# A routing step between attention and experts: tile-wise scan, coarser rounding, and a deeper queue of slot gathers

## The chip, the cores and the metric

The kernel runs on one core of one Trainium2 chip. The metric is the device time of one execution in microseconds. The kernel before takes 824.23 us (median of 3 runs, 823.07 to 826.52). The program is a single launch, and all of what follows happens inside it.

## The reference, cut to what matters

Three parts follow each other. Attention (4 batches, 8 heads, 576 tokens, head width 64) gives an x of 4 x 576 rows of 512 numbers. A mixture of 8 experts then sends every token to exactly one expert. A last block (matmul, relu, a 3-tap convolution along the tokens, sigmoid gate, matmul) makes the output. The change touches the routing of the mixture:

```python
logits = einsum('bsd,de->bse', x, w_gate)
local_gate = 1 / (1 + exp(-(x @ w_local)))
for b in range(B):
    prev_e = -1
    for s in range(S):
        fresh_e = argmax(logits[b, s])
        e = fresh_e if s == 0 or local_gate[b, s] < 0.5 else prev_e
        prev_e = e
        p = softmax(logits[b, s])
        out[b, s] = p[e] * (relu(x[b, s] @ w1[e]) @ w2[e])
```

So a token takes either its own best expert or that of the token before it. The expert of a token depends on a chain that runs along the whole sequence of a batch, and starts anew with each batch.

## The kernel before, in words

Each engine runs one list of instructions in a fixed order, and semaphores hold the engines together. Attention works through 16 pairs of heads. For each pair, the vector engine (DVE), the scalar engine (ACT), GpSimd (POOL) and TensorE (PE) have work that is interleaved by hand. Beside it, 6 of the 8 weight pieces of the first two experts are split by ACT (a high part, `high_part`, L800) and POOL (the rest, `low_part`, L810), because every expert matmul is made of three products of such parts. A ring holds the weights of two experts: `w1` and `w2` of one expert are two pieces each.

The routing lies between attention and experts, and nothing else runs on PE meanwhile. Its steps, with the lines of `before.py`:

- `scale_gates` (L559) writes the gate products of each pair of heads, and `add_heads` (L568) sums the 8 heads of a batch into `logit`.
- `vector_route` L920 to L926 makes one code per token (8 for expert 0 down to 1 for expert 7, and 0 where the token follows its predecessor). Tokens lie on partitions, and 20 columns are the tiles: 5 tiles a batch, of which the last has 64 tokens.
- PE turns the codes (L886) so that each of 4 batches is one row of 576. DVE scans each row (L933, L934) so that a 0 takes the code before it. PE turns it back (L890).
- L937 makes a one-hot of expert and token. PE counts it (L894, L895), and L943 to L957 compute for each token a place in the order by expert, its slot (place over 128) and its row in that slot. Each expert starts at a multiple of 128, so a slot of 128 rows belongs to one expert. There are 25 slots.
- L959 to L965 build a slot one-hot and a row one-hot per tile, and PE sums 40 products (L900) to find out which token goes to each row of each slot. L967 writes this to `token_of`.
- L970 to L980 make the numbers that PE and ACT read as registers, and L984 to L990 compute each token's weight. L992 copies the convolution's weights out of PSUM.

`finish` (L534, L551) writes attention's last piece of x for the store to `x_rows` in DRAM, and the SyncE queue (SP) stores it and then loads `w2` of expert 1.

POOL gathers the 25 slots from `x_rows` with indirect DMAs (L1001): 4 of them, then the low part of piece 2 of expert 1, 4 gathers, the low part of piece 3, the other 17 gathers, and after those the low parts of experts 2 to 7. `gather_slots` uses two semaphores in turn and waits before gather s until gather s-2 has landed.

PE works slot by slot: `turn_x(s+1)` (L1067), `output(s-1)` (L1099), `turn_h(s)` (L1110) and `hidden(s+1)` (L1086). `hidden` of the first slot of an expert waits until POOL has written the two low parts of that expert's `w1`. ACT loads the next expert's `w1` into the ring when the expert two before it has had its last `hidden`. On DVE `move_x`, `relu`, `move_h` and `move_y` take the values out of PSUM.

## Time and profile before

| | |
|---|---|
| median of 3 runs | 824.23 us (823.07 to 826.52) |
| the profiled execution's own time | 831.8 us |
| its span, first to last instruction | 830.1 us |
| mean granted TensorE clock | 0.955 of full speed |
| PE busy | 758.2 us (91%) |
| DVE busy | 454.5 us (55%) |
| POOL busy | 413.1 us (50%) |
| ACT busy | 285.3 us (34%) |
| from the last gate product (237.88) to the first expert matmul (263.15) | 25.3 us |

The times are those of one profiled execution, from its first instruction. The profiled execution was 7.6 us longer than the median of the runs. A busy engine is not one at its peak, and the idle time of an engine costs nothing unless a chain of waits leads through it to the end.

### The profile page before, as it was taken

The numbers are of one execution on the slowest core, as the hardware profiler recorded it, in microseconds if no ns is written. First come the engines' busy times: TensorE is split into PE (matmuls) and PEld (weight loads), VectorE is DVE, ScalarE is ACT, GpSimd is POOL, SyncE is SP. The second block draws the span as 40 slices with busy tenths as digits, with TensorE's granted clock in tenths as the row PEclk, the third lists the DMA queues.
The fourth block names the chain that finished last, engine by engine and source line by source line (L and its number), as shares of the span: only waits on it lengthen the run. The fifth ranks groups of instructions, "written<-read, shape, count | busy, mean of one in ns | idle before, by whom it ended". The sixth has DMA issues, their size and how long they took to land.

```text
span 830.1 us, 14798 instructions
## 1 busy us (share of the span) xinstructions
PE 758.2 (91%) x4920; PEld 632.1 (76%) x4920; DVE 454.5 (55%) x986; ACT 285.3 (34%) x574; POOL 413.1 (50%) x454
## 2 busy tenths in 40 slices
PE   4599999999965997999999999999497999999998
PEld 2378878778754786888888888887397988979786
DVE  4366767767655543444454354453369971946800
ACT  2368777766611012131111311100144432524401
POOL 6468988999704637654644574400534430312300
PEclk9889999999985998999999999999689899999999
DMA  7855785665332467333334544200311111010011
GB/s 178 271 134 160 207 235 138 166 174 141 90 96 91 135 218 264 114 127 127 114 129 141 199 138 150 82 26 26 107 37 42 28 56 39 1 39 13 13 51 51
DMA packets 97255, 94.42 MB, mean 114 GB/s; under 512 B 61709, under 2 KB 70949, under 8 KB 97189
## 3 DMA queue, kind: packets, MB, share of 16 engines
q1 hardware_dynamic: 80148, 48.17, 21.0%
q10 hardware_dynamic: 13568, 34.08, 11.7%
q0 software_dynamic: 3472, 11.28, 4.7%
q8 instruction: 44, 0.72, 0.4%
q14 instruction: 23, 0.18, 0.1%
HBM read 77.44 MB, written 16.06 MB: 113 GB/s over the span
## 4 chain that ended last, share of the span: by engine, by line
PE 68%; DVE 14%; DMA 7%; POOL 4%; issue 4%; ACT 2%; SPq 1%; POOLq 0%; DVEq 0%; ACTq 0%
PE row_bank L1099 14%; PE wide_bank L1086 14%; PE row_bank L1278 8%; PE score_ps L263 5%; DVE conv L1325 5%; PE turn_ps L291 5%; PE turn_ps L390 5%; DMA x_slots<-x_rows,token_of 4%; PE wide_bank L1266 4%; DVE conv L1323 3%; POOL ring L810 2%; PE wide_bank L1110 2%; PE score_ps L257 2%; PE turn_ps L372 2%; PE turn_ps L268 2%
## 5 line engine op out<-in xcount | busy, mean ns | idle before, releaser
L810 POOL TENSOR_TENSOR ring<-raw_w,ring 128x2048 fp32r<-128x2048 f32 x30 | 137.5, 4608 | 88.6 <-ACT ring L800 88.5
L1086 PE MATMUL wide_bank<-ring,xs_tr 128*128 x600 | 148.1, 404 | 7.2 <-POOL ring L810 4.7
L1099 PE MATMUL row_bank<-ring,h_tr 128*128 x600 | 145.0, 398 | 1.9 <-DVE h_tr L1157 1.9
L800 ACT ACTIVATE ring<-raw_w 128x2048 fp32r<-128x2048 f32 x36 | 67.2, 1905 | 230.7 <-DMA raw_w<-in_moe_w_dram 201.2
L1086 PEld LDWEIGHTS wide_bank<-ring,xs_tr 128*128 128x128 f32 x600 | 114.3, 194 | 31.8 <-issue 8.1
L1099 PEld LDWEIGHTS row_bank<-ring,h_tr 128*128 128x128 f32 x600 | 112.0, 190 | 25.4 <-issue 2.1
L1266 PE MATMUL wide_bank<-x_tr,ring 128*128 128x288 f32 x768 | 110.6, 304 | 1.3 <-DVE x_tr L1299 1.3
L1240 POOL TENSOR_TENSOR conv<-h_pad,conv 128x576 f32<-128x576 f32 x32 | 48.1, 1503 | 122.8 <-ACT conv L1350 122.7
L1266 PEld LDWEIGHTS wide_bank<-x_tr,ring 128*128 128x128 f32 x768 | 106.8, 195 | 2.1 <-DVE x_tr L1299 1.7
L1278 PE MATMUL row_bank<-ring,g_tr 128*128 128x512 f32 x432 | 100.9, 394 | 3.0 <-ACT out_sb L1382 3.0
L1278 PEld LDWEIGHTS row_bank<-ring,g_tr 128*128 128x128 f32 x432 | 81.9, 191 | 21.0 <-DVE g_tr L1306 4.1
L624 ACT ACTIVATE prob<-score,row_min 128x128 f32<-128x128 f32 (+2 forms) x144 | 83.4, 581 | 11.8 <-DVE row_min L491 10.1
L491 DVE CUSTOM_DVE_ANT_0 score<-score_ps,bias 128x128 f32<-128x128 f32 (+2 forms) x144 | 71.6, 514 | 17.3 <-POOL bias L207 8.1
L1143 DVE TENSOR_SCALAR h_sb<-wide_bank 128x512 f32<-128x512 f32 x50 | 34.6, 691 | 75.4 <-PE wide_bank L1086 75.4
L1162 DVE COPY y_sb<-row_bank 128x512 f32<-128x512 f32 x25 | 17.3, 693 | 104.2 <-PE row_bank L1099 104.2
L1325 DVE SCALAR_TENSOR_TENSOR conv<-h_pad,conv_col,conv 128x576 f32<-128x576 f32 x64 | 60.0, 937 | 2.3
L263 PE MATMUL score_ps<-k_tr,q_tr 64*128 64x128 f32 (+3 forms) x256 | 50.9, 497 | 6.2 <-DVE row_min L491 4.5
L1323 DVE TENSOR_SCALAR conv<-h_pad,conv_col 128x576 f32<-128x576 f32 x32 | 32.3, 1009 | 43.9 <-ACT h_pad L1367 43.0
L207 POOL TENSOR_SCALAR bias<-ncum_row,cum_col 128x128 f32<-128x128 f32 (+2 forms) x96 | 45.9, 478 | 19.6 <-DVE row_min L491 19.1
L1001 POOL DMA_INDIRECT x_slots<-x_rows,token_of x25 | 23.9, 955 | 61.1 <-DVE token_of L967 32.5
L291 PE MATMUL turn_ps<-identity,prob 128*128 128x128 f32 x320 | 51.8, 286 | 0.0
L1226 POOL DMA_INDIRECT y_tok<-y_sorted,place_i x20 | 20.3, 1016 | 57.5 <-DMA y_sorted<-y_sb 53.0
(179 smaller groups left out, 1039.2 us busy)
## 6 DMA issues: line engine op xcount, KB each, us to landing
raw_w<-in_moe_w_dram ACTq DMA_DIRECT2D x12, 2048.0 KB, 10.1
ncum_row<-cum_rows SPq DMA_DIRECT2D x16, 576.0 KB, 4.1
raw_w<-in_moe_w_dram SPq DMA_DIRECT2D x4, 2048.0 KB, 9.8
y_sorted<-y_sb SPq DMA_DIRECT2D x25, 256.0 KB
ncum_tail<-cum_rows SPq DMA_DIRECT2D x32, 144.0 KB, 4.4
out_dram<-out_sb ACTq DMA_DIRECT2D x18, 256.0 KB, 2.0
q_nat<-in_q_dram SPq DMA_DIRECT2D x32, 128.0 KB, 4.1
k_nat<-in_k_dram SPq DMA_DIRECT2D x32, 128.0 KB, 3.4
```

The costliest lines, as they stand in the source:

```text
L263: nc.tensor.matmul(out[:, hh, 0:(i + 1) * P], q_tr[u][at, i * P:(i + 1) * P], k_tr[u][at, 0:(i + 1) * P], start=True, stop=True).then_inc( ...
L291: last = nc.tensor.transpose(bank[:, at + j * P:at + (j + 1) * P], prob[unit(p, n) % 4][:, j * P:(j + 1) * P], identity[:, :])
L491: nc.vector.tensor_tensor_reduce(out=o, in0=a, in1=b, scale=1.0, scalar=3.0e38, op0=ALU.add, op1=ALU.min, accum_out=row_min[:, at % 4:at % ...
L624: nc.scalar.activation(prob[at % 4][:, 0:w], score[at % 3][:, 0:w], ACT.Exp, bias=row_min[:, at % 4:at % 4 + 1], scale=-1.0, accum_out=row ...
L800: nc.scalar.activation(high, whole, ACT.Copy).then_inc(high_ready, 1)
L810: nc.gpsimd.tensor_tensor(low, whole, high.bitcast(F32), ALU.subtract).then_inc(low_ready, 1)
L1086: last = nc.tensor.matmul(h_bank[:, half, :], xs_tr[:, a, kb, :], ring[:, bass.ds(n, 1), b, at:at + FH].rearrange("p a c -> p (a c)"), sta ...
L1099: last = nc.tensor.matmul(y_bank[:, :], h_tr[:, a, kb, :], ring[:, bass.ds(n, 1), 2 + b, kb * D:(kb + 1) * D].rearrange("p a c -> p (a c)" ...
L1266: last = nc.tensor.matmul(wide_bank[j % 2][:, half, 0:HALF], ring[:, 0, w, col:col + P], x2_tr[:, x, kb, at:at + HALF], start=kb == 0 and ...
L1278: last = nc.tensor.matmul(row_bank[outs % 2][:, :], g_tr[:, a, kb, lo:hi], ring[:, 0, 2 + w, kb * D:(kb + 1) * D], start=kb == 0 and (a, w ...
L1323: ins = V.tensor_scalar(c[:, :], h[:, 0:S], w, None, ALU.mult)
L1325: ins = V.scalar_tensor_tensor(c[:, :], h[:, k:k + S], w, c[:, :], ALU.mult, ALU.add)
```

## The change

The kernel after does the following:

- **Five gathers on their way.** `slot_loaded` has five semaphores, and gather s waits for gather s-5. POOL issues 2 gathers, the low part of piece 2, 1 gather, the low part of piece 3, and then the other 22.
- **Scan by tile with a carry.** The 20 tiles become 20 rows of 128 after one turn on PE. Each is scanned by itself; PE turns it back and also spreads the last element of each tile over all partitions; DVE scans those 20 ends into a `carry` and puts it in where the tile's own scan has still 0. The unused half of each batch's last tile gets codes above 8, and its rows of the row one-hot are set to 0 once, and no longer rewritten.
- **Places rounded to 128s.** With 1.5 x 2^30 as the rounding constant an addition rounds to a multiple of 128, which takes a multiplication out of two places (three instructions become two, and two become one). The row comes out negative and is compared with negative numbers; the token number is split into the partition and the tile's first token.
- **Heads added in two steps.** 6 of a batch's 8 heads are summed one pair of heads earlier, and the last two are added by two short instructions.
- **Order on DVE.** The two instructions of `finish` lie behind the scan and behind the one-hot, instead of both ahead of the scan. The token weights and the copy of the convolution's weights come behind `move_x(0)`; PE waits for that copy only at `output(0)`.

The diff without the declarations of tiles and semaphores:

```diff
@@ attention, vector_part: add_heads
+            b, at = p // PER_B, slice(p // PER_B * NT, (p // PER_B + 1) * NT)
+            if p % PER_B == PER_B - 2:
+                dve.wait_ge(part_ready, p + 1)
+                nc.vector.tensor_reduce(logit[:, at, :], gate_part[:, :, 0:H - 2, :].rearrange("p i h e -> p i e h"),
+                                        AX.X, ALU.add).then_inc(logit_part, 1)
             if p % PER_B == PER_B - 1:
-                nc.vector.tensor_reduce(logit[:, NT * b:NT * (b + 1), :], gate_part[:, :, :, :].rearrange("p i h e -> p i e h"),
-                                        AX.X, ALU.add).then_inc(logit_ready, 1)
+                dve.wait_ge(logit_part, 2 * b + 1)
+                nc.vector.tensor_tensor(logit[:, at, :], logit[:, at, :], gate_part[:, :, H - 2, :], ALU.add).then_inc(logit_part, 1)
+                dve.wait_ge(logit_part, 2 * b + 2)
+                nc.vector.tensor_tensor(logit[:, at, :], logit[:, at, :], gate_part[:, :, H - 1, :], ALU.add).then_inc(logit_ready, 1)
...
         scale_gates(PAIRS - 2)
+        add_heads(PAIRS - 2)
         move_tail_end(PAIRS - 1)
@@ mixture
-    ROUND = 1.5 * 2.0 ** 23
+    ROUND = 1.5 * 2 ** 30
...
+        nc.gpsimd.iota(back_i[:, :], [[-1, P]], base=0, channel_multiplier=0)
+        nc.gpsimd.iota(slot_at_i[:, :], [[P, SLOTS]], base=int(ROUND), channel_multiplier=0)
+        nc.gpsimd.iota(token_i[:, 0:1], [[1, 1]], base=0, channel_multiplier=1)
...
@@ tensor_route
-        for i in range(TB):
-            n = min(P, S - i * P)
-            last = nc.tensor.transpose(code_rows[:, i * P:i * P + n], by_batch[0:n, i, :], identity[0:n, 0:n])
+        nc.tensor.transpose(wide_bank[0][0:T, 0, 0:P], small["rank_code"][:, :], identity[:, :]).then_inc(code_turned, 1)
         pe.wait_ge(seq_ready, 1)
-        for i in range(TB):
-            last = nc.tensor.transpose(bank[0][:, i * B:(i + 1) * B], expert_seq[:, i * P:(i + 1) * P], identity[0:B, 0:B])
+        nc.tensor.matmul(bank[0][:, T:2 * T], expert_seq[:, P - 1:P].to_broadcast([T, P]), identity[0:T, 0:T], start=True, stop=True)
+        nc.tensor.transpose(bank[0][:, 0:T], expert_seq[:, :], identity[0:T, 0:T]).then_inc(expert_turned, 1)
@@ vector_route
-        V.memset(expert_seq[:, S:TB * P], 0.0)
-        finish()
+        V.memset(row_is[TAIL:P, :, :].rearrange("p (b i) c -> p b i c", i=TB)[:, :, TB - 1, :], 0.0)
+        V.memset(carry[:, 0:1], 0.0)
         then(V.tensor_scalar(keep[:, :], code_rows, 0.0, None, ALU.is_equal))
-        V.tensor_tensor_scan(expert_seq[:, 0:S], keep[:, :], code_rows, 0.0, ALU.mult, ALU.add).then_inc(seq_ready, 1)
+        V.tensor_tensor_scan(expert_seq[:, :], keep[:, :], code_rows, 0.0, ALU.mult, ALU.add).then_inc(seq_ready, 1)
+        finish[0]()
...
+        inner, ends = bank[0][:, 0:T], bank[0][:, T:2 * T]
+        then(V.tensor_scalar(carry_keep[:, :], ends, 0.0, None, ALU.is_equal))
+        then(V.tensor_tensor_scan(carry[:, 1:1 + T], carry_keep[:, :], ends, 0.0, ALU.mult, ALU.add))
+        then(V.scalar_tensor_tensor(expert[:, :], inner, 0.0, carry[:, 0:T], ALU.is_equal, ALU.mult))
+        then(V.tensor_tensor(expert[:, :], inner, expert[:, :], ALU.add))
+        V.tensor_tensor(oh[:, :, :], expert[:, :].unsqueeze(1).to_broadcast([P, E, T]),
+                        code[:, :].unsqueeze(2).to_broadcast([P, E, T]), ALU.is_equal).then_inc(onehot_ready, 1)
+        finish[1]()
...
-        then(V.tensor_scalar(tiles_of[:, :], upto[:, :, T - 1], 1.0, 1.0 / P, ALU.max, ALU.mult))
-        then(V.tensor_scalar(tiles_of[:, :], tiles_of[:, :], 0.5 - 0.5 / P, ROUND, ALU.add, ALU.add))
-        then(V.tensor_scalar(tiles_of[:, :], tiles_of[:, :], -ROUND, float(P), ALU.add, ALU.mult))
+        then(V.tensor_scalar(tiles_of[:, :], upto[:, :, T - 1], 1.0, (P - 1) / 2, ALU.max, ALU.add))
+        then(V.tensor_scalar(tiles_of[:, :], tiles_of[:, :], ROUND, -ROUND, ALU.add, ALU.add))
...
-        then(V.tensor_scalar(slot[:, :], place[:, :], 1.0 / P, 0.5 / P - 0.5, ALU.mult, ALU.add))
-        then(V.tensor_scalar(slot[:, :], slot[:, :], ROUND, -ROUND, ALU.add, ALU.add))
-        then(V.scalar_tensor_tensor(row[:, :], slot[:, :], -float(P), place[:, :], ALU.mult, ALU.add))
+        then(V.tensor_scalar(slot[:, :], place[:, :], -(P - 1) / 2, ROUND, ALU.add, ALU.add))
+        V.scalar_tensor_tensor(row[:, :], slot[:, :], -ROUND, place[:, :], ALU.add, ALU.subtract)
+        then(V.tensor_tensor(slot_is[:, :, :], slot_at[:, :].unsqueeze(1).to_broadcast([P, T, SLOTS]),
+                             slot[:, :].unsqueeze(2).to_broadcast([P, T, SLOTS]), ALU.is_equal))
-        V.tensor_tensor(slot_token[:, 0, :, :], slot_is[:, :, :], slots_across(token[:, 0, :]), ALU.mult)
+        V.tensor_scalar(slot_token[:, 0, :, :], slot_is[:, :, :], inside[:, :], None, ALU.mult)
...
@@ pool_route, pool_experts, gather_slots
-            above(pool, slot_loaded[s % 2], 16 * (s // 2))
+            above(pool, slot_loaded[s % SLOT_SEMS], 16 * (s // SLOT_SEMS))
-        gather_slots(pool, 0, 4)
+        gather_slots(pool, 0, 2)
         low_part(pool, 1, 1, 2)
-        gather_slots(pool, 4, 8)
+        gather_slots(pool, 2, 3)
         low_part(pool, 1, 1, 3)
-        gather_slots(pool, 8, SLOTS)
+        gather_slots(pool, 3, SLOTS)
@@ tensor_experts, vector_experts
+            if s == 0:
+                pe.wait_ge(conv_ready, 1)
...
-        pe.wait_ge(conv_ready, 1)
...
         move_x(0)
+        vector_weights(dve, then)
         relu(0)
```

## Rows read from the trace of the kernel before

**Rows 1.** The chain that ended last, 225 to 345: start us, us, engine and line.
```profile
238.17 0.80 DVE logit L568
...
240.74 1.22 PE wide_bank L886 x5
...
241.99 0.76 DVE keep L933
...
242.77 1.35 DVE expert_seq L934
...
244.17 0.70 PE bank L890 x5
...
251.31 0.59 DVE slot_token L963
...
255.49 0.20 DVE token_of L967
```

**Rows 2.** Timeline, PE: start us, us, line, count, idle before and its releaser.
```profile
260.36 1.08 PE L1067 MATMUL bank<-identity,x_slots 128*128 128x128 f32 x4 [4.68 <-DVE conv_col L992]
...
327.56 8.27 PE L1086 MATMUL wide_bank<-ring,xs_tr 128*128 x24 [4.66 <-POOL ring L810]
...
342.40 5.73 PE L1086 MATMUL wide_bank<-ring,xs_tr 128*128 x24
```

**Rows 3.** Windows: stretch, its us, busy of five engines, PE clock, DMA share, GB/s.
```profile
322.90:327.60 4.70, 0.04 (x2) 0.04 (x1) 2.35 (x4) 2.25 (x2) 4.70 (x3) 0.84 0.82 273
```

**Rows 4.** Timeline, POOL: the gathers and the low parts.
```profile
256.60 1.17 POOL L1001 DMA_INDIRECT x_slots<-x_rows,token_of  x1 [32.52 <-DVE token_of L967]
...
260.46 0.94 POOL L1001 DMA_INDIRECT x_slots<-x_rows,token_of  x1 [1.44 <-DMA x_slots<-x_rows,token_of]
...
278.37 0.96 POOL L1001 DMA_INDIRECT x_slots<-x_rows,token_of  x1 [0.16 <-issue]
...
297.37 0.94 POOL L1001 DMA_INDIRECT x_slots<-x_rows,token_of  x1 [3.03 <-DMA x_slots<-x_rows,token_of]
...
317.38 0.94 POOL L1001 DMA_INDIRECT x_slots<-x_rows,token_of  x1 [4.72 <-DMA x_slots<-x_rows,token_of]
```

**Rows 5.** Timeline, DVE, of the routing and the end of attention.
```profile
233.66 0.28 DVE L507 COPY tail_end_tr<-turn_ps 64x128 f32<-64x128 f32 x1
...
240.60 0.32 DVE L927 TENSOR_TENSOR shifted<-logit,top 128x160 f32<-128x160 f32 x1
240.87 0.11 DVE L928 MEMSET expert_seq<- 4x64 f32 x1
240.91 0.62 DVE L534 TENSOR_TENSOR x_nat<-turn_ps,row_inv 128x512 f32<-128x512 f32 x1
...
246.21 0.49 DVE L943 TENSOR_TENSOR_SCAN upto<-tile_keep,wide_bank 128x160 f32<-128x160 f32 x1 [0.99 <-PE wide_bank L894]
...
251.82 3.34 DVE L965 TENSOR_SCALAR row_is<-index,row 128x128 bf16<-128x128 bf16 x20
```

**Rows 6.** Timeline, PE, end of the routing: one short transpose.
```profile
255.38 0.30 PE L904 MATMUL row_bank<-identity,conv_nat 24*128 24x24 f32 x1
```

**Rows 7.** Timeline, the later gathers of the last block, issued without a wait.
```profile
590.69 0.95 POOL L1226 DMA_INDIRECT y_tok<-y_sorted,place_i  x1 [0.30 <-issue]
```

**Rows 8.** Timeline: load and use of expert 1's w2; use of expert 2's w1.
```profile
242.60 0.51 SPq L789 DMA_DIRECT2D raw_w<-in_moe_w_dram  x1
252.39 3.71 ACT L800 ACTIVATE ring<-raw_w 128x2048 fp32r<-128x2048 f32 x2 [11.10 <-DMA raw_w<-in_moe_w_dram]
...
302.15 3.72 ACT L800 ACTIVATE ring<-raw_w 128x2048 fp32r<-128x2048 f32 x2 [46.05 <-DMA raw_w<-in_moe_w_dram]
```

**Rows 9.** A DVE instruction beside one of POOL, last block.
```profile
619.00 1.43 POOL L1240 TENSOR_TENSOR conv<-h_pad,conv 128x576 f32<-128x576 f32 x1 [0.78 <-ACT conv L1350]
619.39 1.32 DVE L1293 TENSOR_SCALAR y_tok<-y_tok,weight 128x512 f32<-128x512 f32 x1
```

**Rows 10.** The source view of L1293: duration in ns, min/median/max.
```profile
L1293 DVE TENSOR_SCALAR y_tok<-y_tok,weight x20: 468/484/1711, 591.4 to 717.6; 128x512 f32<-128x512 f32 x16, 64x512 f32<-64x512 f32 x4
```

More of the change, by code:

```diff
@@ L749, in mixture @@
     x_slots = sb("x_slots", [P, SLOTS, D], where=region)
+    exps = sb("exps", [P, T, E], where=region)
+    oh, picked = (sb(n, [P, E, T], where=region) for n in ("onehot", "picked"))
+    mass, chosen = (sb(n, [P, T], where=region) for n in ("mass", "chosen"))
     route = ExitStack()
-    small = {n: sb(n, [P, T], where=route) for n in ("top", "flag", "rank_code", "mass", "chosen", "place", "slot", "row")}
-    by_token = {n: sb(n, [P, T, E], where=route) for n in ("is_top", "shifted", "exps")}
-    by_expert = {n: sb(n, [P, E, T], where=route) for n in ("onehot", "upto", "where_to", "picked")}
+    small = {n: sb(n, [P, T], where=route) for n in ("top", "flag", "rank_code", "place", "slot", "row")}
+    by_token = {n: sb(n, [P, T, E], where=route) for n in ("is_top", "shifted")}
+    by_expert = {n: sb(n, [P, E, T], where=route) for n in ("upto", "where_to")}
     per_e = {n: sb(n, [P, E], where=route) for n in ("tiles_of", "tiles_upto", "base")}
-    keep = sb("keep", [B, S], where=route)
-    expert_seq = sb("expert_seq", [B, TB * P], where=route)
+    keep = sb("keep", [T, P], where=route)
+    expert_seq = sb("expert_seq", [T, P], where=route)
+    carry_keep, expert = (sb(n, [P, T], where=route) for n in ("carry_keep", "expert"))
+    carry = sb("carry", [P, 1 + T], where=route)
     slot_is = sb("slot_is", [P, T, SLOTS], BF16, where=route)
@@ L778, in mixture @@
     conv_turned, conv_ready = sem("conv_turned"), sem("conv_ready")
-    slot_loaded = [sem(f"slot_loaded{n}") for n in range(2)]
+    SLOT_SEMS = 5
+    slot_loaded = [sem(f"slot_loaded{n}") for n in range(SLOT_SEMS)]
     def last_batch(t):
@@ L880, in tensor_route @@
+        nc.vector.tensor_copy(tile_token[:, :], token_i[:, 1:1 + T])
+        nc.vector.tensor_copy(back[:, :], back_i[:, :])
+        nc.vector.tensor_copy(slot_at[:, :], slot_at_i[:, :])
+        nc.vector.memset(first[TAIL:P, :].rearrange("p (b i) -> p b i", i=TB)[:, :, TB - 1], 2.0 * E).then_inc(tokens_ready, 1)
     def tensor_route(pe):
-        by_batch = small["rank_code"][:, :].rearrange("p (b i) -> p i b", i=TB)
-        code_rows = wide_bank[0][0:B, :, :].rearrange("p a c -> p (a c)")
@@ L988, in vector_route, with scalar_route, vector_weights @@
+    def scalar_route(act):
+        act.wait_ge(shifted_ready, 1)
+        nc.scalar.activation(exps[:, :, :], by_token["shifted"][:, :, :], ACT.Exp).then_inc(exps_ready, 1)
+    def vector_weights(dve, then):
+        V = nc.vector
+        then(V.tensor_reduce(mass[:, :], exps[:, :, :], AX.X, ALU.add))
+        then(V.tensor_scalar(mass[:, :], mass[:, :], 1e-9, None, ALU.add))
+        then(V.reciprocal(mass[:, :], mass[:, :]))
         then(V.tensor_tensor(picked[:, :, :], oh[:, :, :], exps[:, :, :].rearrange("p t e -> p e t"), ALU.mult))
-        then(V.tensor_reduce(small["chosen"][:, :], picked[:, :, :].rearrange("p e t -> p t e"), AX.X, ALU.add))
@@ L990, in vector_route @@
-        then(V.tensor_tensor(weight[:, :], small["chosen"][:, :], small["mass"][:, :], ALU.mult))
+        then(V.tensor_reduce(chosen[:, :], picked[:, :, :].rearrange("p e t -> p t e"), AX.X, ALU.add))
+        then(V.tensor_tensor(weight[:, :], chosen[:, :], mass[:, :], ALU.mult))
         dve.wait_ge(conv_turned, 1)
         V.tensor_copy(conv_col[:, :], row_bank[0][:, 0:K * KF]).then_inc(conv_ready, 1)
-    def scalar_route(act):
-        act.wait_ge(shifted_ready, 1)
-        nc.scalar.activation(by_token["exps"][:, :, :], by_token["shifted"][:, :, :], ACT.Exp).then_inc(exps_ready, 1)
@@ L1126, in tensor_experts, with vector_experts @@
         output(SLOTS - 1)
-    def vector_experts(dve):
+    def vector_experts(dve, then):
         V = nc.vector
@@ L1442, in _ @@
             finish = att[3](dve, mix["vector"][0])
-            mix["vector"][1](dve, finish)
-            mix["vector"][2](dve)
+            then = mix["vector"][1](dve, finish)
+            mix["vector"][2](dve, then)
             mix["vector"][3](dve)
```

69 lines of the change are left out of this document (29 added, 40 removed).

## The prediction

> **What bounds the kernel now.** I read the page first: PE is busy for 91% of the span, so a change that PE does not wait for is worth nothing. Then I read the chain of waits from 225 to 345, because the change lies there. Up to 255.7 the chain is almost only DVE, with short pieces of PE between [rows 1]: each instruction of the routing waits for the one before it, and what it takes is paid in full. PE then starts the first slot at 260.36 [rows 2], when two things end together. The copy of the convolution's weights ended at 260.26, by the releaser in that row. The first gather was issued at 256.60, and the third, which waits for its landing, started at 260.46 [rows 4]; the wait ends some 0.26 before the start, so the landing was at 260.20. Third, I read the chain and PE's timeline after that: from 261 to 327 the chain goes through POOL and its gathers and not through PE, although PE works without a pause. It does so because of one pause later on. Before the first `hidden` of expert 2 (327.56) PE sat idle for 4.66 and waited for POOL's low parts, and that `hidden` took 8.27 where the next took 5.73 [rows 2]. In the pause the mean granted clock was 0.84 [rows 3]: TensorE was taken from 2.4 to 1.2 GHz and had to win its clock back. So the pause costs 4.66 + (8.27 - 5.73) = 7.2. POOL was late because its last gather was issued at 317.38 [rows 4], and the two low parts (4.5 each) follow only then. ACT had had the high parts ready from 304 on [rows 8].
>
> So there are two places: the routing, and the pause at 323. After 342 PE has no pause up to the last slot, and what starts ACT's loads there is PE's own progress, which moves along.
>
> **The routing, step by step** (negative is time saved; most short DVE instructions step by 0.21, as `token_of` does with 0.20 [rows 1]).
>
> - Heads: the sum of 8 heads takes 0.80 [rows 1]; two short instructions of 45 elements take 2 x 0.23: -0.34. The sum of 6 heads (at most 0.8) lies in DVE's idle time after 233.7. It pushes the copy of the tail, done at 233.94 [rows 5], to 234.6, and PE uses it at 235.1. In three earlier batches 0.6 is added in one pair and 0.35 taken from the next; the 0.80 that stands there now did not lengthen its pair, so I count 0, and at most 3 x 0.3 = +0.9.
> - Codes turned and DVE freed: five transposes take 1.22, and `keep` starts at 241.99, 1.29 after the codes [rows 1]. One transpose is 0.30 [rows 6]. DVE now has, in place of `finish`, a memset of 512 bf16 elements and a tiny one behind `shifted`, which ends at 240.92 [rows 5]. The trace shows no such memset: at least 0.11 as L928 [rows 5], at most 0.6 as 500 elements of a product, L963 [rows 1]. I take 0.25, nearer to the memset: `keep` starts 0.55 after the codes: -0.74 (bounds -0.9 and -0.35).
> - `keep` on 128 in place of 576 columns: 0.30, as the copy of 128 columns from PSUM (0.28 [rows 5]), for 0.76: -0.46.
> - The scan: 576 columns take 1.35 [rows 1], 160 take 0.49 [rows 5]; along this line 128 take 0.43: -0.92.
> - Turned back: 0.70 and hand-overs, 0.77 in all [rows 1]. A transpose and a small product of 20 columns lie between 0.3 and 0.7, and beside them DVE runs the large half of `finish` (0.62 [rows 5]); 0.66: -0.11. The small half hides behind the counts on PE.
> - The carry: four short instructions: +0.86.
> - Rounding: one instruction fewer for the tiles (-0.21) and one for the slots, and the row no longer waited for (-0.32).
> - The first token product: 0.59 now as a product of two tiles. As a bf16 instruction with one scalar per partition its nearest row is L965: 128 columns step by 3.34/20 = 0.17 [rows 5]. So 500 columns lie between 0.17 and 0.59; I take 0.30: -0.29.
>
> The sum is -2.53 for `token_of`, -2.6 for PE, because the landing of gather 0 (3.6 after its issue) is 0.1 below what held PE before. With the memset, carry and products at their bounds it lies between -1.5 and -3.1.
>
> **What the order costs.** The large half of `finish` comes 0.8 later and the small half some 2.2, so SP stores x later and issues the load of expert 1's `w2` at 244.5 in place of 242.60. It takes 9.8 into use [rows 8], so it lands at 254.3. Gather 0 is issued at 254.1 and its data follow about 1 later, so they just miss each other. If the load is late, gather 0 shares the DMA engines; under later weight loads POOL waited 3.03 and 4.72 for a landing [rows 4], where it waited 1.44 for the first, without one. I count 0, and at most +2.3. The weights now stand ahead of `relu(0)` on DVE: 2.2 of work from 260.4 on, and `relu(0)` is not wanted before 265.9, the half of `hidden(0)`. PE wants its result at 268.9. So it costs 0; without the cover it would be 2.2. POOL's three more constants at the start (0.8) lie in an idle time of 6.2 before it gets its first data.
>
> One thing stands against moving the weights. In the last block a DVE instruction beside one of POOL took 1.32, where its median is 0.48, and it ended 0.28 after POOL's did [rows 9, 10]. The weights would now run beside low parts of 4.6. Blocked once, they end at about 267.2, and `relu(0)` still ends in time; blocked at the worst place they cost PE some 0.4. I leave this at 0 and keep 0.4 for the range. The Trainium skill, "SBUF — State Buffer", section "Who interferes with whom", says why: VectorE in a two-port mode, or with two SBUF inputs, and GpSimd take one shared pair of ports in turn, each for a whole instruction. The trace agrees by the row above. By this rule the slots' other DVE work, which reads PSUM, would not hold up the denser gathers.
>
> **The pause.** With five on their way a gather costs POOL its own 0.95 and 0.30 between: the later gathers of the last block run at that step of 1.25 [rows 7]. Now POOL's steps are: gathers 0 and 1 at 254.1 and 255.4; the low part of piece 2 as soon as ACT has its high part (load 254.3 + 1.9 = 256.2), to 261.1; gather 2; the low part of piece 3 to 266.8; 22 gathers x 1.25 = 27.5 to 294.4. Gather 2 lands by 265, and PE wants it at 276. Then POOL is free. Expert 2's `w1` is in use at 302.15 now [rows 8] and 2.6 earlier then, as PE's progress starts its load; its low parts run from 301.5 to 310.6. PE wants them at 320.3 (327.56 - 4.66 - 2.6, [rows 2]). The cover is 9.7, so the pause is gone with its slow `hidden`: -7.2. Next in line are the low parts of expert 2's `w2`, from 320.6 to 329.9, wanted at about 338.5, and of expert 3's `w1`, to about 340, wanted some 5 later. PE has no pause there.
>
> **The sum.** -2.6 - 7.2 = -9.8 against the profiled execution (831.8, its span 830.1), so 822.0 for the profile of after. It was 7.6 above the median of the runs shown, 824.23; the same difference off that median gives 814.4.
>
> **The rivals.**
>
> - *Only the routing gains.* The pause stays, or was never so long outside the profiled execution: it hangs on landings of gathers, and the runs shown are 7.6 shorter than the profiled one. For it: the last gather waited 4.72 for a landing [rows 4], while a weight load was on its way, and in the pause the DMA engines were 82% busy [rows 3]. Against it: 22 gathers may take 2.0 each before PE is late, (320.3 - 9.2 - 266.9) / 22, and their own step is 1.25. The time: 824.2 - 2.6 = 821.6.
> - *The first gather collides.* The load of `w2` lands after 255 and slot 0 comes 2.3 later. For it: the load and the gather are now 0.2 apart, not 4. The time: 824.2 - 0.3 - 7.2 = 816.7.
> - *The DMA engines set the pace* (slower than before). 22 gathers now stand behind the second low part, not 17, and if their pace is that of the transfers and not of the waits, nothing is won by a deeper queue. From 297.37 to 317.38 seven steps took 2.86 each [rows 4]. At that pace the 22 would end at 266.9 + 62.9 = 329.8, and `hidden` of expert 2 would start at 339.0 in place of 320.3: a pause of 18.7 and 2.5 for the clock, less the 7.2 of today and the 2.6: +11.4, 835.6. It is slower than before from a pace of 2.34 on, where POOL ends at 318.35 as it does now. Against it: 16 steps from 278.37 took 2.44 each with only two on their way, each landing 3.6 or more after its issue, so half a landing and a hand-over explain them.
>
> **How the numbers follow.** The forecast has 0.77, only the routing 0.12, the collision 0.07, the DMA pace 0.04. The range takes in the first three: its low end is the routing at -3.2 (813.8), less 1.2, the distance of the fastest of the three runs from their median; its high end is the second case, 822.0. The likeliest case alone reaches from 812.6 to 816.8 (routing at -1.5, attention +0.9, the ports +0.4). A change within 0.5% (820.1 to 828.3, about what can be told from none) holds the second case and the edge of the slow one: 0.12; slower 0.03; faster 0.85.
>
> **What would show it.** `token_of` should start at about 253.0, gather 0 at 254.1 and the first `hidden` at 260.6; the gathers should step by 1.25 after the second low part and end before 300; no idle time before the sixth `hidden`, and all but the first 5.7 long. The prediction is wrong if the gathers step by over 2, if gather 0 takes over 4.5 to land, or if the pause of 4.66 comes back before a later expert.

## The result, and the profile after

| | before | after |
|---|---|---|
| median | 825.09 us (4 runs, 823.07 to 826.52) | 843.33 us (4 runs, 840.34 to 844.86) |
| profiled execution, span | 831.8, 830.1 | 842.74, 841.0 |
| mean granted clock | 0.955 | 0.953 |

The ratio is 1.0217 (95% interval 1.0172 to 1.0261): the kernel became 2.2% slower, where I had forecast 814.4 and given slower a chance of 0.03.

I read the changed kernel in the same order as the one before. First the routing, from the chain that ended last (start us, us, engine and line), which answers to [rows 1]:

```profile
238.74 0.26 DVE gate_part L559
...
241.51 0.11 issue
241.62 0.27 DVE row_is L943
241.92 0.28 DVE keep L948
...
242.23 0.42 DVE expert_seq L949
...
242.69 0.61 PE bank L904 x2
...
254.04 0.20 DVE token_of L986
...
255.14 3.56 DMA x_slots<-x_rows,token_of
```

The routing did what it should. From the last gate product to `token_of` it took 254.04 - 238.74 = 15.30, before 255.49 - 237.88 = 17.61: a gain of 2.31. (The gate product itself came 0.86 later, in attention, where DVE and PE have the same work but for one sum of six heads. It is not a measured cost: over the profiles of the kernel before and its variants in this study the same product started anywhere from 235.07 to 238.02, over those of the kernel after from 236.47 to 239.18. The group means are some 1.2 apart, and I did not find out whether that is the cost of the split sum, for which I had kept at most 0.9.)

Then PE's timeline (start us, us, line, count, idle time before and what ended it). It answers to [rows 2]:

```profile
261.63 8.21 PE L1106 MATMUL wide_bank<-ring,xs_tr 128*128 x24 [1.71 <-DVE xs_tr L1158]
...
272.13 5.87 PE L1106 MATMUL wide_bank<-ring,xs_tr 128*128 x24 [0.85 <-DVE xs_tr L1158]
...
286.50 0.70 PE L1121 MATMUL row_bank<-ring,h_tr 128*128 x2 [0.93 <-issue]
289.29 0.37 PE L1132 MATMUL wide_bank<-identity,h_sb 128*128 128x128 f32 x1 [2.08 <-issue]
...
293.52 0.37 PE L1132 MATMUL wide_bank<-identity,h_sb 128*128 128x128 f32 x1 [2.43 <-issue]
296.34 0.37 PE L1132 MATMUL wide_bank<-identity,h_sb 128*128 128x128 f32 x1 [2.45 <-issue]
...
300.91 7.45 PE L1106 MATMUL wide_bank<-ring,xs_tr 128*128 x24 [0.86 <-DVE xs_tr L1158]
...
315.03 5.84 PE L1106 MATMUL wide_bank<-ring,xs_tr 128*128 x24
...
327.54 5.84 PE L1106 MATMUL wide_bank<-ring,xs_tr 128*128 x24
```

The loss is plain here. The third `hidden` starts 28.8 after the second, where a slot takes 12.3 to 12.5. Between them PE executes eight transposes of `turn_h`, which take 1.0 elsewhere, in the ten microseconds from 289.3. What ended the idle time is "issue": the profile shows no semaphore that PE waited for. In the trace's own list of instructions, single instructions of PE's sequencer (the part that reads the instruction stream and hands work to the array), a change of a register or a wait that is already satisfied, take 0.70 each, the first at 277.94. I call this the trickle. The sixth `hidden` (starts at 340.05), ahead of which the kernel before had its idle stretch, has none, as I had forecast.

PE is not the only engine that is held. DVE's timeline in the same stretch (`remote` marks a signal whose sender the profile did not find):

```profile
294.96 0.69 DVE L1164 TENSOR_SCALAR h_sb<-wide_bank 128x512 f32<-128x512 f32 x1 [18.93 <-remote]
299.29 0.69 DVE L1156 CAST xs_tr<-bank 128x512 fp32r<-128x512 f32 x1 [3.64 <-remote]
```

The second `relu` piece of slot 1 needs the matmul that the trace has ended at 278.00, and starts 16.96 after it, 0.02 after the increment of its semaphore is recorded (294.93). `move_x` for slot 2 starts 20.85 after its last transpose (278.43); in the kernel before these two distances are 0.04 and 0.21. The third `hidden` waits for this `move_x`. So PE's slow instructions are only one part of the picture: DVE acted late too. The recorded increment points to a late signal from PE, but the list of semaphore updates has gaps in dense stretches, so that a late DVE is not ruled out.

The windows (stretch, its us, busy of PE, PE's weight loads, DVE, ACT and POOL with counts, PE clock, DMA share, GB/s) show this stretch, which ends with the gathers:

```profile
282.00:290.00 8.00, 3.43 (x10) 1.90 (x11) 0.00 (x0) 0.00 (x0) 6.17 (x7) 0.83 0.66 202
290.00:300.00 10.00, 2.34 (x7) 1.05 (x6) 1.38 (x2) 0.00 (x0) 3.98 (x5) 0.50 0.74 159
300.00:315.00 15.00, 14.14 (x60) 11.42 (x60) 6.82 (x11) 0.00 (x0) 0.00 (x0) 0.85 0.39 143
```

PE worked 2.34 of 10 us, and so the granted clock fell to 0.50, the lower of its two levels (1.2 GHz). The `hidden` behind it takes 7.45.

POOL's timeline answers to [rows 4]:

```profile
263.25 4.57 POOL L828 TENSOR_TENSOR ring<-raw_w,ring 128x2048 fp32r<-128x2048 f32 x1
267.98 0.96 POOL L1022 DMA_INDIRECT x_slots<-x_rows,token_of  x1 [0.16 <-issue]
269.24 0.94 POOL L1022 DMA_INDIRECT x_slots<-x_rows,token_of  x1 [0.30 <-issue]
...
294.25 0.95 POOL L1022 DMA_INDIRECT x_slots<-x_rows,token_of  x1 [0.30 <-issue]
318.63 9.16 POOL L828 TENSOR_TENSOR ring<-raw_w,ring 128x2048 fp32r<-128x2048 f32 x2 [23.43 <-ACT ring L818]
```

The gathers step by 1.25 and end at 295.2, as forecast. PE's first slow instruction comes 10 us into this dense row, the full trickle after 14, and PE recovers when the last gather has landed (its last packet ends at 299.6).

Where the 10.9 between the two profiled spans are, by the start of each `hidden`:

| part | after - before, us |
|---|---|
| first gather issued at 255.14, before at 256.60 | -1.5 |
| from the second `hidden` to the third (28.78, before 12.29) | +16.5 |
| from the third to the fourth (14.12, clock) | +1.8 |
| the idle stretch and its slow `hidden` (two steps of 17.19 and 14.84, now 12.51 each) | -7.0 |
| 19 more slots at 12.51 in place of 12.29 | +4.1 |
| the rest: first slot +0.1, last output -1.2, last block -1.9 | -3.0 |

What follows the last `output` took between 242.5 and 245.2 over all kernels of this study, so the -1.9 of the last block says nothing. Two things are to be explained: the trickle (+18.3), and a slot period 0.22 longer, in every slot.

### The profile page after: what moved, and what is told of

Its sections match the earlier page's. It is cut to its first block, busy times and chain, and to the rows that moved or that the text cites. A ratio compares the mean times of both kernels' runs of the same rounds, so it can differ in the third digit from the quotient of the medians.

```text
span 841.0 us, 14806 instructions
## 1 busy us (share of the span) xinstructions
PE 760.4 (90%) x4914; PEld 627.9 (75%) x4914; DVE 463.6 (55%) x998; ACT 285.6 (34%) x574; POOL 413.0 (49%) x457
## 3 DMA queue, kind: packets, MB, share of 16 engines
q1 hardware_dynamic: 80148, 48.17, 20.9%
## 4 chain that ended last, share of the span: by engine, by line
PE 73%; DVE 14%; issue 3%; another core or an unknown queue 3%; DMA 3%; ACT 1%; POOL 1%; SPq 1%; POOLq 0%; DVEq 0%; ACTq 0%
PE wide_bank L1106 17%; PE row_bank L1121 16%; PE row_bank L1300 8%; PE score_ps L263 5%; DVE conv L1347 5%; PE turn_ps L291 5%; PE turn_ps L390 5%; PE wide_bank L1288 4%; DVE conv L1345 3%; PE wide_bank L1132 2%; PE score_ps L257 2%; PE turn_ps L372 2%; PE turn_ps L268 2%; DVE g_tr L1328 2%
## 5 line engine op out<-in xcount | busy, mean ns | idle before, releaser
L1106 PE MATMUL wide_bank<-ring,xs_tr 128*128 x600 | 150.1, 406 | 3.4 <-DVE xs_tr L1158 3.4
L1121 PE MATMUL row_bank<-ring,h_tr 128*128 x600 | 147.0, 399 | 4.1 <-issue 2.2
L1300 PE MATMUL row_bank<-ring,g_tr 128*128 128x512 f32 x432 | 99.2, 390 | 2.9 <-ACT out_sb L1404 2.9
L1183 DVE COPY y_sb<-row_bank 128x512 f32<-128x512 f32 x25 | 17.3, 691 | 101.1 <-PE row_bank L1121 101.1
L207 POOL TENSOR_SCALAR bias<-ncum_row,cum_col 128x128 f32<-128x128 f32 (+2 forms) x96 | 45.9, 478 | 18.2 <-DVE row_min L491 17.7
L207 POOL TENSOR_SCALAR bias<-ncum_diag,cum_col 128x128 f32<-128x128 f32 x128 | 47.2, 372 | 3.4 <-POOL ncum_diag_tail L217 2.6
L214 POOL TENSOR_TENSOR ncum_diag<-ncum_row,mask 128x1024 f32<-128x1024 f32 x16 | 37.8, 2366 | 20.8 <-DMA ncum_tail<-cum_rows 20.7
```

The source lines that it names most:

```text
L207: return nc.gpsimd.tensor_scalar(out, row, col, 1.0, ALU.add, ALU.mult)
L1106: last = nc.tensor.matmul(h_bank[:, half, :], xs_tr[:, a, kb, :], ring[:, bass.ds(n, 1), b, at:at + FH].rearrange("p a c -> p (a c)"), sta ...
L1121: last = nc.tensor.matmul(y_bank[:, :], h_tr[:, a, kb, :], ring[:, bass.ds(n, 1), 2 + b, kb * D:(kb + 1) * D].rearrange("p a c -> p (a c)" ...
L1300: last = nc.tensor.matmul(row_bank[outs % 2][:, :], g_tr[:, a, kb, lo:hi], ring[:, 0, 2 + w, kb * D:(kb + 1) * D], start=kb == 0 and (a, w ...
```

## The experiments

**Which part makes PE trickle?** Theory: the density of the gathers, which five semaphores allow. Rivals: something else in the change, or where its tiles stand.

```diff
-    SLOT_SEMS = 5          (kernel after)
+    SLOT_SEMS = 2
```

> The changed kernel with two gathers on their way in place of five (the order of gathers and low parts on GpSimd stays as changed). Theory A (the dense gathers starve TensorE's dispatch): the trickle of TensorE between 282 and 299 goes, the gathers step by 1.6 to 2.4 us, and the time falls from 843 to about 826 to 830; what remains above 825 is the slower slots. Rival B (the trickle comes from something else in the change, the placement of tiles or the instruction stream): TensorE still trickles, 840 to 845.

Measured: 827.0 against 826.49, ratio 1.0029 (0.9996 to 1.0062). No trickle; the gathers step by 1.3 to 2.4, and some by 3 to 6. The slot period, from one `hidden` to the next, stays 12.51. So five semaphores alone cost 843.3 - 827.0 = 16.3 us (15.5 by the two ratios, each against the kernel before as it ran beside it), and all the rest of the change together shows no gain.

```diff
-    slot_loaded = [sem(f"slot_loaded{n}") for n in range(2)]          (kernel before)
+    slot_loaded = [sem(f"slot_loaded{n}") for n in range(5)]
```

(with the waits of POOL and PE by `s % 5`)

> The kernel before with five gathers on their way and nothing else changed; its gathers and low parts keep their order (4, low part, 4, low part, 17). Theory A: the last 17 run back to back and TensorE trickles during them: 12 to 17 us more, 835 to 842. Rival B: no trickle; the pause of 4.7 before the first hidden of expert 2 goes too, 817 to 825.

Measured: 834.83, ratio 1.0108 (1.0049 to 1.0168), at the lower edge of what I expected. Its gathers step by 1.25 and PE trickles here too, one slot later:

```profile
289.92 0.39 PE L1086 MATMUL wide_bank<-ring,xs_tr 128*128 x1 [2.02 <-issue]
292.03 0.37 PE L1067 MATMUL bank<-identity,x_slots 128*128 128x128 f32 x1 [1.72 <-issue]
294.82 0.37 PE L1067 MATMUL bank<-identity,x_slots 128*128 128x128 f32 x1 [2.42 <-issue]
```

Its dense row has 17 gathers and not 22, and it costs 13.5 (a step of 25.8 for 12.3). Its slot period is 12.29. So the cause of the trickle is the deeper queue, and the cause of the longer period lies elsewhere. SP's sequencer shows the same: a branch of 702 ns and a register operation of 701 ns at 291 to 293.

**Bytes, density, or the number on their way?**

```diff
-            pool.indirect_dma_start(out=x_slots[:, s, :], out_offset=None, in_=x_rows,
+            short = x_rows.rearrange("n (a c) -> (n a) c", a=8)
+            pool.indirect_dma_start(out=x_slots[:, s, 0:D if s < 3 else D // 8], out_offset=None, in_=x_rows if s < 3 else short,
...
-                                           x_slots[:, s, kb * P:(kb + 1) * P], identity[:, :])
+                                           x_slots[:, min(s, 2), kb * P:(kb + 1) * P], identity[:, :])
```

> Leaves the computation: from slot 3 on a gather brings 256 bytes a row instead of 2 KB (128 descriptors as before), and the experts of those slots read slot 2's tokens. Theory A (it is the instruction stream of GpSimd's indirect transfers, one each 1.25 us, that starves the other sequencers, whatever they carry): gathers still 1.25 us apart, PE still trickles at about 0.70 us an instruction from some 14 us after the dense run begins, time 838 to 845. Theory B (it is the bytes: 22 transfers of 256 KB on the DMA engines that also carry instructions): the trickle is gone, hidden(2) starts about 29 us after the first gather, time 825 to 831. In both the slot period stays 12.5.

Measured: 841.82, ratio 1.023 (1.0175 to 1.0284). In its windows the DMA engines are busy for 0.18 and 0.37, and PE starves all the same:

```profile
282.00:290.00 8.00, 1.51 (x4) 0.51 (x3) 0.00 (x0) 0.00 (x0) 6.17 (x7) 0.65 0.18 26
290.00:300.00 10.00, 3.23 (x9) 2.00 (x9) 3.73 (x6) 0.00 (x0) 2.33 (x3) 0.50 0.37 13
```

26 GB/s in place of 202, and the same loss. It is not the transfers' bandwidth. Each gather still has 128 rows; no run has fewer rows at the same step, so whether the rows or the gathers count is not shown.

Next, five semaphores and three memsets of a spare 128 x 384 tile on POOL between gathers (each behind the one before):

```
if s > 3:
    for n in range(3):
        above(pool, filled, 3 * (s - 4) + n)
        nc.gpsimd.memset(filler[:, :], 0.0).then_inc(filled, 1)
```

> Five semaphores as in the change, but three small memsets of GpSimd stand ahead of each gather from slot 4 on, so that a gather goes every 2.2 to 2.6 us. If the density of the gathers is the cause: no trickle, hidden(2) some 29 us after the first gather, 825 to 830. If it is the number of semaphores or transfers in flight at once (five allowed): the trickle stays and the time is 838 or more. Slot period 12.5 either way.

Measured: 835.02, ratio 1.013 (1.0079 to 1.018), steps of 2.49, and no trickle: hidden(2) came 29.4 after the first gather. The time missed my range for another reason. The gathers now ended late, and with them the low parts of expert 2: its `hidden` came 20.9 after the last, and the next 14.4 later. That is the idle stretch of [rows 2], grown.

```diff
-                for n in range(3):
+                for n in range(1):
```

> Five semaphores, one small memset of GpSimd between gathers, which should put them 1.65 us apart: between the 1.25 us with which PE trickled and the 1.8 us mean of two semaphores with which it did not. If the load grows without bound above what the queues can take, and this is above it, hidden(2) comes 33 to 45 us after the first gather; if 1.65 us is below it, about 29 us and 826 to 830.

Measured: 824.12 (one run), below the 826 to 830 of my second case, with no trickle. The gathers step by 1.55 and not by 1.65, and this is enough. POOL's timeline and the windows:

```profile
268.89 0.95 POOL L1028 DMA_INDIRECT x_slots<-x_rows,token_of  x1 [0.16 <-issue]
269.84 0.44 POOL L1026 MEMSET filler<- 128x384 f32 x1
270.44 0.95 POOL L1028 DMA_INDIRECT x_slots<-x_rows,token_of  x1 [0.16 <-issue]
```
```profile
282.00:290.00 8.00, 8.00 (x43) 6.60 (x42) 4.30 (x7) 0.00 (x0) 7.18 (x11) 1.00 0.68 199
290.00:300.00 10.00, 10.00 (x49) 8.14 (x48) 5.23 (x9) 0.00 (x0) 7.75 (x13) 1.00 0.94 322
```

PE is full, beside as much DMA traffic as the trickling kernel had, or more. Still five may be on their way, and some four were. An estimate from the packets of the gathers' queue, 80 to a gather and taken in order: in the middle of the dense row of the kernel after, a gather's last packet ended some 3.3 after its issue, so 3.3 / 1.25 = 2.6 were on their way; in e15, for the gathers issued from 289 to 297, it ended 6 to 7 after, about four at 1.55. The opposite case, the kernel after with three semaphores:

```diff
-    SLOT_SEMS = 5
+    SLOT_SEMS = 3
```

> The kernel after with three semaphores. A gather lands some 2.9 to 3.3 us after its issue, so three on their way go at 1.25 us or little more: if density is all that counts, PE trickles nearly as with five, hidden(2) later than 40 us after the first gather and 838 or more; if the number on their way counts by itself, hidden(2) at 29 to 35 us and below 832.

Measured: 841.52 (one run), and the trickle is there, as in my first case, though hidden(2) came earlier than I had it: 38.2 after the first gather, and hidden(3) 56.2 after it. Its 22 gathers take (296.40 - 268.35) / 21 = 1.34 each:

```profile
268.35 0.96 POOL L1022 DMA_INDIRECT x_slots<-x_rows,token_of  x1 [0.16 <-issue]
...
296.40 0.94 POOL L1022 DMA_INDIRECT x_slots<-x_rows,token_of  x1 [0.67 <-DMA x_slots<-x_rows,token_of]
```

So neither the number of semaphores nor that on their way counts by itself; the rate does, with a bound between one gather in 1.34 and one in 1.55 us, from one run at each end. And the length of the row does:

```diff
+            if s in (11, 19):
+                for n in range(20):
+                    above(pool, filled, 20 * (s // 19) + n)
+                    nc.gpsimd.memset(filler[:, :], 0.0).then_inc(filled, 1)
```

> Five semaphores, and GpSimd pauses for 20 memsets (about 8 us) ahead of gathers 11 and 19: dense rows of at most eight gathers (10 us), where PE began to trickle some 14 us into the dense row. If the trickle needs a long dense row, it is gone, hidden(2) some 29 us after the first gather, and the time 825 to 831. If a share of it comes with every dense gather, hidden(2) comes 35 to 45 us after the first gather.

Measured: 828.75 (one run). With rows of at most eight gathers at 1.25 and 10.6 between, hidden(2) came 28.6 after the first gather and PE's steps stay at 12.5. A beginning of the same is there: several `relu` and `move_x` start 1.7 to 2.6 after the matmul that they wait for, and not 0.2 or less, but PE did not have to wait for them. (Its idle stretch before expert 2 is 2.39.) What fills up in a long dense row is not seen in any view. The profile's chain calls it "another core or an unknown queue". It is not the loading of PE's instructions, by what the profile counts. The Trainium skill, "Runtime: NRT & Kernel Launch", section "Instruction fetch mechanics", says that a sequencer fetches the next block of 16 KiB of instructions while it executes the current one. The trace agrees: blocks of this size come once per 230 to 306 of PE's instructions. The DMA view of the kernel after has no such packet from 276 to 300, only the gathers (queue, packets, MB, share of 16 engines):

```profile
q0 software_dynamic: 1379, 4.50, 70.9%
```

The next block came at 303.4, 268 PE instructions after the last, which is on time. In e16 a block did come inside the slow stretch, at 295.67, and took 0.94, as elsewhere (0.88 to 1.46). The mechanism stays open. So does one rival: every execution on record carries a span and a granted clock, so all were recorded in some form, and no run shows whether PE trickles when nothing is recorded.

**Why is a slot 0.22 longer?** A step from one expert matmul to the next takes 233.3 ns in place of 228.2 in `hidden` and 228.6 in `output`. First guess: the new tiles shifted everything by 32 bytes against multiples of 64.

```diff
+    sb("align_pad", [P, 8])          ahead of `gates`, in the kernel after (e2) and before (e4)
```

> The changed kernel with 32 bytes of padding ahead of its tiles, so that ring, slots and xs_tr start at multiples of 64 bytes again as in the kernel before. Theory A: the trickle stays (it depends on the gathers), and if the placement is what lengthens the slots, a slot takes 12.29 again in place of 12.51: 843 less 4.8, about 838. Rival B (placement causes the trickle too): trickle gone, 821 to 826. If placement matters for neither: 843 and 12.51.

> The kernel before with 32 bytes of padding, so that its tiles start 32 bytes off multiples of 64, as in the changed kernel. If placement is what lengthens the slots: 12.51 for each in place of 12.29, 825 plus 5, about 830. If it does not matter: 825 and 12.29.

Measured: after with 32 bytes more, 842.02 and still 12.51; before with 32 bytes more, 826.36 and still 12.29. Not that: the padding stood ahead of ring and tiles alike. Second guess: TensorE's instruction stream, from which the change took seven transposes.

```
for n in range(7):
    nc.tensor.transpose(wide_bank[0][0:T, 0, 0:P], rank_code, identity)
```

> The kernel after with seven repeated transposes in the routing's TensorE part, so that every later TensorE instruction stands at the same place of its stream as in the kernel before (the change had taken seven out). If the place in the stream sets the step of the expert matmuls, the slot period goes from 12.51 back to 12.29 and the time from 843 to about 838 to 840; if not, 12.51 and 843 to 845. The trickle under the gathers stays in both.

Measured: 846.1, ratio 1.0268 (1.0223 to 1.0314), and 12.51. Not that either. Third: the distance between the ring and `xs_tr` (`h_tr` stands a fixed 8,192 bytes behind `xs_tr`). The change had moved `exps`, `onehot`, `picked`, `mass` and `chosen` out of the routing's own region, so this distance grew from 182,272 to 184,384 bytes.

```
sb("region_pad", [P, 528], where=region)     # e7; 16 in e9, 512 in e10
```

> The kernel before with 2,112 unused bytes a partition ahead of the routing's tiles, so that xs_tr and h_tr stand as far from the weights' ring as in the kernel after. If that placement sets the matmul step of 233 instead of 229 ns, the slot period becomes 12.5 and the time 829 to 832; if not, 12.29 and 825 to 827.

Measured: 826.82, ratio 1.0015 (0.9977 to 1.0053), and the period is 12.51. The period follows the placement. The time did not follow it in full: with slower slots PE comes later to expert 2, and what exceeded a slot there was 13.2 - 12.5 = 0.7, in the kernel before 17.2 - 12.3 = 4.9.

> The kernel before with 64 unused bytes ahead of the routing's tiles: xs_tr and h_tr stand 64 bytes further from the weights' ring, at 182,336 bytes in place of 182,272 (89 times 2,048). If the step of the expert matmuls depends on where the turned tile stands within 2,048 bytes against the weights that are read with it, the slot period goes from 12.29 to 12.51. If it is some other property of the kernel of run e7 (how far up in memory the tiles stand), it stays 12.29.

> The same with 2,048 unused bytes, nearly the 2,112 of run e7: the distance is again a multiple of 2,048. By relative place: slot period 12.29. By height in memory: 12.51, as with 2,112.

Measured, one run each: with 64 bytes 824.01 and a period of 12.51, with 2,048 bytes 824.79 and 12.29. The periods decide here; single times cannot. Two `hidden` of e9 and two of e10 from PE's timeline (start us, us):

```profile
396.58 5.84 PE L1087 MATMUL wide_bank<-ring,xs_tr 128*128 x24
409.09 5.84 PE L1087 MATMUL wide_bank<-ring,xs_tr 128*128 x24
```
```profile
398.93 5.73 PE L1087 MATMUL wide_bank<-ring,xs_tr 128*128 x24
411.22 5.73 PE L1087 MATMUL wide_bank<-ring,xs_tr 128*128 x24
```

Distances of 182,272 and 184,320 bytes (89 and 90 times 2,048) are fast, 182,336 and 184,384 slow. What counts is how the stationary tile stands against the moving one; only the remainders 0 and 64 were tried, so the true unit may be smaller than 2,048. In the kernel after, `mass` went ahead of the ring (96 bytes) and 32 bytes of padding behind it, with two semaphores:

```diff
+    mass = sb("mass", [P, T])
-    mass, chosen = (sb(n, [P, T], where=region) for n in ("mass", "chosen"))
+    chosen = sb("chosen", [P, T], where=region)
+    sb("region_pad", [P, 8], where=region)
-    SLOT_SEMS = 5
+    SLOT_SEMS = 2
```

> The kernel after with two semaphores (run e1), one small tile put ahead of the ring and 32 bytes of padding, so that xs_tr stands 184,320 bytes from the ring, 90 times 2,048, where the kernel after has 184,384. If the relative place sets the step: slot period 12.29, no trickle, first gather still at about 255, time 820 to 823, ratio below 1. If not: 12.51 and 825 to 828.

Measured: 822.51, ratio 0.9982 (0.9941 to 1.0023), period 12.25. The period obeyed. It also rules out that the address of `xs_tr` by itself counts: against the kernel after without its five moved tiles, `xs_tr` stands 32 + 2,112 bytes further in e2 and 96 + 2,048 in e11, the same 2,144, and e2 is slow and e11 fast. Against e1 the ratio fell by 0.0047, some 3.9 us (the two intervals overlap). That is less than 24 x 0.26 = 6.2, because the idle stretch came back at the shorter period (steps of 17.3 and 14.5).

**Is the idle stretch the low parts behind the gathers?**

```
gather_slots(pool, 3, 18)      # from 8 in the kernel before
low_part(pool, 2, 0, 0); low_part(pool, 2, 0, 1)
gather_slots(pool, 18, 21)
low_part(pool, 2, 0, 2); low_part(pool, 2, 0, 3)
gather_slots(pool, 21, SLOTS)
...                            # then the low parts of the experts from 3 on
```

> The kernel of run e11 (two semaphores, tiles placed), and GpSimd cuts the low parts of the third expert's first matrix between gathers 17 and 18 and those of its second between 20 and 21, in place of behind the last gather. If the idle stretch ahead of the sixth hidden and the slow `hidden` behind it come from those low parts standing behind the gathers: that step goes from 17.3 to 12.3 us and the next from 14.5 to 12.3, the time from 822.5 to 815 to 818. If PE waits there for the turned token tile (slow landings), the step stays above 15 and the time at 820 or more.

> The kernel before with this order of GpSimd's work and nothing else. By the same reading the steps become 12.3 and 12.3, the time 817 to 820 against 824 to 825; the routing's 2.3 us are all that e13 has beyond it. Otherwise 823 or more.

Measured: e13 820.05, ratio 0.9955 (0.9927 to 0.9983); e14 820.71, ratio 0.9969 (0.9944 to 0.9994). In both the stretch is gone, every slot takes 12.25 or 12.29. POOL and PE of e13:

```profile
294.40 0.95 POOL L1024 DMA_INDIRECT x_slots<-x_rows,token_of  x1 [3.57 <-DMA x_slots<-x_rows,token_of]
300.94 9.19 POOL L830 TENSOR_TENSOR ring<-raw_w,ring 128x2048 fp32r<-128x2048 f32 x2 [5.59 <-ACT ring L820]
310.27 0.96 POOL L1024 DMA_INDIRECT x_slots<-x_rows,token_of  x1
```
```profile
306.58 5.71 PE L1115 MATMUL wide_bank<-ring,xs_tr 128*128 x24
318.83 5.71 PE L1115 MATMUL wide_bank<-ring,xs_tr 128*128 x24
```

The low parts no longer wait for the gathers behind them; they start when ACT's high part is ready, at 300.94. So the reading was right, but the worth is smaller than the profile said: e14 gains (1 - 0.9969) x 823.3 = 2.6 at the median, not 7.2. The executions seem to differ in it: before ranged over 9.8 us here (819.9 to 829.7) and e14 over 5.3 (818.6 to 823.9), with nearly the same fastest times. Against their expectations e13 is 2.1 and e14 0.7 above the upper end.

**The change, mended.** One memset between gathers, and the tiles placed as in e11; five semaphores and all the rest as in the change (the diffs of e15 and e11 together, without the last two lines).

> The change as written, five semaphores, with one memset of GpSimd between gathers (run e15) and the tiles placed 184,320 bytes from the ring (run e11): both losses out, nothing of the change undone. If the accounting holds: gathers 1.55 us apart, no idle stretch ahead of the sixth hidden, slot period 12.25, first gather at 253.5 to 255.5, time 815 to 819, some 6 to 8 below before, which would be most of the gain that I had predicted. If spacing the gathers brings the idle stretch back at the shorter period: 820 or more.

Measured: 819.3 (11 runs, 816.16 to 821.36), ratio 0.9953 (0.9927 to 0.9978). Every slot from the second on takes 12.25 to 12.29, and there is no idle stretch. The gathers step by 1.55. With both losses taken out the change is worth (1 - 0.9953) x 822.8 = 3.9 us, as much as e13. The time is 0.3 above the range that I expected and the gain is short of the 6 to 8, though the profile shows no third loss. No kernel of this study was faster than these two at the median.

## Why the prediction was wrong, step by step

- **The routing, -2.53 for `token_of`.** Right: -2.31 measured in the chain, from the last gate product. `keep` started 0.64 after the codes (241.92 - 241.28), where I had taken 0.55: DVE's own `shifted` and the memset ended it, as worked out.
- **The order's costs, 0.** Right. Expert 1's `w2` did not collide with gather 0, which landed 3.56 after its issue. The lock that I had left at 0, with 0.4 for the range, is there. DVE's timeline shows

```profile
263.46 4.41 DVE L1015 TENSOR_TENSOR weight<-chosen,mass 128x20 f32<-128x20 f32 x1
...
268.00 0.68 DVE L1164 TENSOR_SCALAR h_sb<-wide_bank 128x512 f32<-128x512 f32 x1
```

  a product of 20 columns that takes 4.41 beside a low part on POOL (263.25 to 267.82). This agrees with the rule that I had cited of the Trainium skill, "SBUF — State Buffer", section "Who interferes with whom". The step to the second `hidden` grew by only 0.16, where it moves between 9.4 and 11.0 over the kernels of this study: `relu(0)` still came in time.
- **The pause, -7.2: the step that failed, in two ways.** Its own arithmetic held: the gathers stepped by 1.25, POOL was free at 295.2 (I had 294.4) and the idle stretch was gone. But the cover calculation took PE's progress up to expert 2 as given. I asked what the faster POOL would do for PE and for the DMA engines, and never what a denser row of gathers does to the other engines' sequencers. I put that term at nothing without a reason, and it measured +18.3. The only rows I had for the step of 1.25 ([rows 7]) came from a place with a few gathers, and they could show POOL's rate but not its effect over 27 us. By e12 a row of eight is in fact harmless.
- Second, the size. -7.2 is what the profiled execution lost. I carried its surplus of 7.6 over the median along as a constant, though the stretch itself was part of that surplus. At the median it is worth 2.6 (e14). My first rival had said just that ("never so long outside the profiled execution"), and I gave it 0.12. Without the trickle and the slower slots the forecast should have been -2.3 - 2.6 = -4.9; e17 measured -3.9. With them it is -4.9 + 18.3 + 4.1 = +17.5, an estimate from the profile and e14, for a measured 843.33 - 825.09 = +18.2.
- **The slower rival** named the right place, the 22 gathers behind the second low part, with a mechanism that the runs refute: a pace of the DMA engines above 2.34. The pace was 1.25, and slower pace (e15) is what heals it. That its 835.6 lies on the side of the measured 843.3 is luck. In the case against it I had each landing at 3.6 or more after its issue; the waits show 3.2 for many (the gather of 278.37 let that of 281.83 go after 3.46, with 0.26 of hand-over). The argument does not change by this.
- **The range.** Its high end, 822.0, is called the second case, but that case was priced at 821.6. The measured time lies far above both.
- **What the sum did not hold.** The slot period was no step of it. The change moved five tiles from one region to another, because the weights are now computed later, and with them the stationary operands of 1,200 matmuls. That costs 4.1 in this profile, and the diff shows it only as `where=region` in place of `where=route`.
- The Trainium skill says in the same section that PE never waits for anyone at SBUF's ports. No run here contradicts that for the ports, but it gave me no warning: PE's array was free and its sequencer was not.

## What to carry to other kernels

A deeper queue of GpSimd's indirect DMAs is not free for the others. Gathers of 128 rows in a long row at 1.34 us or less took TensorE's sequencer down to 0.70 us an instruction, and spacing them to 1.55 us with a memset of 0.44 removed it. Prefer to move the work that is wanted first ahead of gathers that are wanted late; that gave as much with two semaphores (e13).

When a change moves an SBUF tile, compare the addresses of matmul operands before and after: here 64 bytes relative to each other were worth 2% of every expert matmul. And a pause that hangs on landings has to be priced at the median of many executions, not from the one that was profiled.

## What the runs showed of the hardware

- In long rows of dense indirect DMAs the sequencers of PE and of SP took 0.70 us for instructions that hold no work, and DVE started up to 20.85 us after the end of the matmul that it waited for (0.21 in the kernel before); the data rate did not matter (26 GB/s or 202), nor the number on their way (2.6, estimated, with the trickle, about four without). The first slow instruction came 10 us into the row (after: 277.94 against 267.98), the full trickle at 14, and it ended with the last landing. The mechanism is not known.
- The step of a 128x512 expert matmul was 227 to 229 ns or 233 ns, by the distance of `xs_tr` from the ring: multiples of 2,048 bytes were fast, 64 bytes more were slow.
- A kernel can hide a loss of one kind in an idle stretch of another: the slower slots of e7 cost 0.22 each, and in sum no more than the interval of its ratio (1.0015, 0.9977 to 1.0053), since PE then waited less for POOL.
